# Token mixing: four real tiles in plain form, the other eight in block products of 48 matmuls

## The edit

Four of the six real tiles (chunks 0, 1, 3, 4 of each batch) stay in plain form: 192 matmuls. The real chunks 2 and 5 join the six imaginary ones as a fourth tile of each block product: 48 matmuls a product, 336 in all. The block operands grow from 11 to 14 jobs. T1 and T2 (four each) follow the splits of tiles 7 to 10, T3 those of tiles 15 to 18, T4 those of tiles 19 to 22. The low halves of the jobs A11A12 (four) and A22 (two) are no longer subtracted on GpSimd: ScalarE writes the negated high half, and a DMA that GpSimd issues adds the raw block to it. There are six staging buffers in place of nine, as T2 takes part of their room.

```diff
-    SPARE = 5
+    SPARE = 2
...
-        wtok = at("wtok", [P, CHUNKS, 2, S], F32R, at_tok)
-        aop = at("aop", [P, 4, CHUNKS // 2, 2, HALF], F32R, at_tok + CHUNKS * 2 * S * 4)
-        spare = at("spare", [P, SPARE, S], F32, at_wc)
+        KT, PLAIN = 4, (0, 1, 3, 4)
+        wtok = at("wtok", [P, len(PLAIN), 2, S], F32R, at_tok)
+        aop = at("aop", [P, 4, KT, 2, HALF], F32R, at_tok + len(PLAIN) * 2 * S * 4)
+        t2_out = at("t2_out", [P, KT, D], F32, at_wc)
+        spare = at("spare", [P, SPARE, S], F32, at_wc + KT * D * 4)
...
+        aop_added = [sem(f"aop_added{n}") for n in range(6)]
...
-        add_weights("mix", [(rows(w_tok_rT, n), wtok[:, n, 0, :], wtok[:, n, 1, :]) for n in range(CHUNKS)])
+        add_weights("mix", [(rows(w_tok_rT, c), wtok[:, n, 0, :], wtok[:, n, 1, :]) for n, c in enumerate(PLAIN)])
...
-        THIRD = CHUNKS // 2
-        A11A12, S2S1, S3S4, A22 = 0, THIRD, 2 * THIRD, 3 * THIRD
+        A11A12, S2S1, S3S4, A22 = 0, KT, 2 * KT, 3 * KT
         JOBS = A22 + 2
+        BY_DMA = [A11A12 + c for c in range(KT)] + [A22, A22 + 1]
+
+        def operand_done(job):
+            if job in BY_DMA:
+                return aop_added[BY_DMA.index(job)], 16
+            return aop_ready, job - S2S1 + 1
...
-        def cut(n, first_half, last_half):
-            return rows(w_tok_iT, n)[:, first_half * HALF:(last_half + 1) * HALF]
+        def cut(n, second, first_half, last_half):
+            w, c = (w_tok_iT, n + second * 3) if n < 3 else (w_tok_rT, 2 + second * 3)
+            return rows(w, c)[:, first_half * HALF:(last_half + 1) * HALF]
 
...
-        for n in range(CHUNKS):
-            add_load(("weight", n), [weights[n][1]], (w_ready, n + 1), n % STAGE)
-        for c, buf in enumerate((2, 3, 0)):
-            add_load(("job", A11A12 + c), [cut(c, 0, 0), cut(THIRD + c, 0, 0)], (aop_ready, A11A12 + c + 1), buf)
-        for c, (w, v_buf) in enumerate(((4, 5), (6, 7), (8, 1))):
-            add_load(("job", S2S1 + c), [cut(c, 0, 1)], (aop_ready, S2S1 + c + 1), w)
-            add_load(("beside", S2S1 + c), [cut(THIRD + c, 1, 1)], (s1_ready, c + 1), v_buf)
-        for c, (w, v_buf) in enumerate(((2, 3), (0, 5), (7, 1))):
-            add_load(("job", S3S4 + c), [cut(c, 0, 1)], (aop_ready, S3S4 + c + 1), w)
-            add_load(("beside", S3S4 + c), [cut(THIRD + c, 0, 1)], (s4_ready, c + 1), v_buf)
-        add_load(("job", A22), [cut(THIRD, 1, 1), cut(THIRD + 1, 1, 1)], (aop_ready, A22 + 1), 4)
-        add_load(("job", A22 + 1), [cut(THIRD + 2, 1, 1)], (aop_ready, A22 + 2), 6)
-        for n in range(CHUNKS, len(weights)):
+        for n in range(len(PLAIN)):
+            add_load(("weight", n), [weights[n][1]], (w_ready, n + 1), n)
+        for c in range(KT):
+            add_load(("job", A11A12 + c), [cut(c, 0, 0, 0), cut(c, 1, 0, 0)], operand_done(A11A12 + c), c)
+        for c, (w, v_buf) in enumerate(((4, 5), (0, 1), (2, 5), (3, 1))):
+            add_load(("job", S2S1 + c), [cut(c, 0, 0, 1)], operand_done(S2S1 + c), w)
+            add_load(("beside", S2S1 + c), [cut(c, 1, 1, 1)], (s1_ready, c + 1), v_buf)
+        for c, (w, v_buf) in enumerate(((4, 5), (0, 1), (2, 5), (3, 1))):
+            add_load(("job", S3S4 + c), [cut(c, 0, 0, 1)], operand_done(S3S4 + c), w)
+            add_load(("beside", S3S4 + c), [cut(c, 1, 0, 1)], (s4_ready, c + 1), v_buf)
+        for c, buf in enumerate((5, 1)):
+            add_load(("job", A22 + c), [cut(2 * c, 1, 1, 1), cut(2 * c + 1, 1, 1, 1)], operand_done(A22 + c), buf)
+        for n in range(len(PLAIN), len(weights)):
             add_load(("weight", n), [weights[n][1]], (w_ready, n + 1), n % STAGE)
...
+            if job >= A22:
+                return aop[:, 2, 2 * (job - A22):2 * (job - A22) + 2, low, :]
             slot = 2 if S2S1 <= job < S3S4 else 0
-            return aop[:, slot:slot + 2, job % THIRD, low, :]
+            return aop[:, slot:slot + 2, job % KT, low, :]
 
...
-                return [(zr[:, b * CHUNKS + c, :], (zr_ready, b * CHUNKS + c + 1)) for c in range(CHUNKS)]
+                return [(zr[:, b * CHUNKS + c, :], (zr_ready, b * CHUNKS + c + 1)) for c in PLAIN]
...
-        def im(k, second, b):
-            return b * CHUNKS + second * THIRD + k
+        def z(k, second, b):
+            part, c = (zi, k + second * 3) if k < 3 else (zr, 2 + second * 3)
+            return part[:, b * CHUNKS + c, :]
+
+        def made(k, second, b):
+            return (zi_ready, b * CHUNKS + k + second * 3 + 1) if k < 3 else (zr_ready, b * CHUNKS + 2 + second * 3 + 1)
+
+        def t1_out(k):
+            return zr[:, PLAIN[k], :]
+
+        def t3_out(k):
+            return zr[:, CHUNKS + PLAIN[k], :]
 
         def right(product, k):
             def block(second, b):
-                c = im(k, second, b)
-                return zi[:, c, :], (zi_ready, c + 1)
+                return z(k, second, b), made(k, second, b)
             return {1: block(0, 0), 2: block(1, 0), 3: block(1, 1),
-                    5: (zr[:, k, :], (t1_ready, k + 1)),
-                    6: (zr[:, THIRD + k, :], (t2_ready, k + 1)),
-                    7: (zr[:, CHUNKS + k, :], (t3_ready, k + 1)),
-                    4: (zr[:, CHUNKS + THIRD + k, :], (t4_ready, k + 1))}[product]
+                    5: (t1_out(k), (t1_ready, k + 1)),
+                    6: (t2_out[:, k, :], (t2_ready, k + 1)),
+                    7: (t3_out(k), (t3_ready, k + 1)),
+                    4: (z(k, 1, 0), (t4_ready, k + 1))}[product]
...
-            p = add_phase("tok", b, [right(product, k) for k in range(THIRD)], DT, "dve", bank0)
+            p = add_phase("tok", b, [right(product, k) for k in range(KT)], DT, "dve", bank0)
...
-                        pe.wait_ge(aop_ready, p.job0 + (k // 2 if p.product == 4 else k) + 1)
+                        pe.wait_ge(*operand_done(p.job0 + (k // 2 if p.product == 4 else k)))
...
-                if n == YDEAD:
-                    act.wait_ge(zr_ready, NCH)
-                    act.wait_ge(zi_ready, NCH)
                 if n == first["ch"]:
-                    act.wait_ge(aop_ready, JOBS)
+                    act.wait_ge(split_lo, PRODUCT_TILE0 + 3 * KT)
+                    act.wait_ge(*operand_done(S3S4 + KT - 1))
+                    act.wait_ge(*operand_done(A22))
+                    act.wait_ge(*operand_done(A22 + 1))
...
+                if job == A11A12:
+                    act.wait_ge(zr_ready, NCH)
+                    act.wait_ge(zi_ready, NCH)
...
+                if job in BY_DMA:
+                    act.activation(operand_tile(job, 1), raw(job), ACT.Copy, scale=-1.0)
                 act.activation(operand_tile(job, 0), raw(job), ACT.Copy).then_inc(aop_hi_ready, 1)
...
-            then = {6: A11A12, 7: A11A12 + 1, 8: A11A12 + 2, 9: S2S1, 10: S2S1 + 1, 11: S2S1 + 2,
-                    22: S3S4, 23: S3S4 + 1, 24: S3S4 + 2, 25: A22, 26: A22 + 1}
+            then = {4: (A11A12, A11A12 + 1), 5: (A11A12 + 2, A11A12 + 3),
+                    6: (S2S1,), 7: (S2S1 + 1,), 8: (S2S1 + 2,), 9: (S2S1 + 3,),
+                    19: (S3S4,), 20: (S3S4 + 1,), 21: (S3S4 + 2,), 22: (S3S4 + 3,), 23: (A22,), 24: (A22 + 1,)}
             for p, until in zip(phases, split_until):
                 while r < until:
                     split(r)
                     if r in then:
-                        operand(then[r])
+                        for job in then[r]:
+                            operand(job)
...
             def t1(k):
 
                 dve.wait_ge(split_lo, k + 1)
-                dve.tensor_tensor(zr[:, k, :], zi[:, im(k, 0, 1), :], zi[:, im(k, 0, 0), :], ALU.subtract).then_inc(t1_ready, 1)
+                dve.wait_ge(*made(k, 0, 1))
+                dve.tensor_tensor(t1_out(k), z(k, 0, 1), z(k, 0, 0), ALU.subtract).then_inc(t1_ready, 1)
 
             def t2(k):
 
-                dve.wait_ge(split_lo, THIRD + k + 1)
+                if k == 0:
+                    dve.wait_ge(theta_done, NCH)
                 dve.wait_ge(t1_ready, k + 1)
-                dve.tensor_tensor(zr[:, THIRD + k, :], zi[:, im(k, 1, 1), :], zr[:, k, :], ALU.subtract).then_inc(t2_ready, 1)
+                dve.wait_ge(*made(k, 1, 1))
+                dve.tensor_tensor(t2_out[:, k, :], z(k, 1, 1), t1_out(k), ALU.subtract).then_inc(t2_ready, 1)
 
             def t3(k):
 
-                dve.wait_ge(split_lo, CHUNKS + k + 1)
-                dve.tensor_tensor(zr[:, CHUNKS + k, :], zi[:, im(k, 1, 1), :], zi[:, im(k, 0, 1), :],
-                                  ALU.subtract).then_inc(t3_ready, 1)
+                dve.wait_ge(split_lo, KT + k + 1)
+                dve.tensor_tensor(t3_out(k), z(k, 1, 1), z(k, 0, 1), ALU.subtract).then_inc(t3_ready, 1)
 
             def t4(k):
 
-                dve.wait_ge(split_lo, CHUNKS + THIRD + k + 1)
+                dve.wait_ge(split_lo, PRODUCT_TILE0 + KT + k + 1)
                 dve.wait_ge(t2_ready, k + 1)
```

(40 more changed lines are left out.)

## The computation

```python
# attention with decay gives x: B=2, S=768, D=512
theta = x @ w_theta
zr, zi = x * cos(theta), x * sin(theta)
y = einsum('ts,bsd->btd', w_tok_r, zr) + einsum('ts,bsd->btd', w_tok_i, zi)
u = x + y
u = u + maximum(u @ w_ch, 0)
# then a gated layer: w_in, gelu, norm, w_sg over tokens, w_out
```

## Baseline

| what | value |
|---|---|
| median of 3 runs | 375.96 us (375.4 to 377.0) |
| profiled execution | 375.42 us, its span 373.6 us |
| PE busy | 362.3 us (97%) |
| DVE busy | 226.6 us (61%) |
| ACT busy | 139.1 us (37%) |
| POOL busy | 141.9 us (38%) |
| chain that ended last | PE 74%, POOL 11%, issue 7%, DVE 4% |

### One profiled run, no edit

How to read it: one execution, slowest core, us unless ns; L and a number is a source line. 1 busy time by engine, 2 the same in 40 slices (tenths; PEclk the granted TensorE clock), 3 DMA queues, 4 the chain that set the end, 5 groups by cost and what they waited for, 6 DMA issues and landing times.

```text
span 373.6 us, 6127 instructions
## 1 busy us (share of the span) xinstructions
PE 362.3 (97%) x2454; PEld 337.8 (90%) x2454; DVE 226.6 (61%) x314; ACT 139.1 (37%) x227; POOL 141.9 (38%) x102
## 2 busy tenths in 40 slices
PE   6899999999999997999999999999999999999996
PEld 5678777778999997999999998998899999999996
DVE  3847967774799899679855451542451148266514
ACT  1557566578522301355342521463327111102100
POOL 4457965424896793087051510137015000000000
PEclk9999999999999998999999999999999999999999
DMA  8974645510392400032111410005000000000304
GB/s 293 391 241 127 187 143 176 199 52 0 98 324 72 139 5 2 0 114 71 41 58 57 128 42 2 0 19 178 2 0 3 0 2 0 2 0 0 145 26 168
DMA packets 17451, 32.73 MB, mean 88 GB/s; under 512 B 2064, under 2 KB 5776, under 8 KB 17424
## 3 DMA queue, kind: packets, MB, share of 16 engines
q1 hardware_dynamic: 16848, 31.73, 25.5%
q10 hardware_dynamic: 576, 0.63, 0.5%
HBM read 29.20 MB, written 3.15 MB: 87 GB/s over the span
## 4 chain that ended last, share of the span: by engine, by line
PE 74%; POOL 11%; issue 7%; DVE 4%; ACT 2%; DMA 1%; ACTq 0%; POOLq 0%; DVEq 0%
PE bank L546 46%; PE ypair L546 15%; PE bank L517 6%; POOL aop L1004 3%; POOL wtok L999 2%; PE ypair L491 2%; POOL qs L973 2%; PE bank L450 2%; POOL ks L985 1%; DVE zr L843 1%; POOL spare L1012 1%; DMA qdec<-in_q_decay 1%; POOL spare L1014 1%; PE ypair L481 1%; PE bank L504 1%
## 5 line engine op out<-in xcount | busy, mean ns | idle before, releaser
L546 PE MATMUL bank<-aop,ring 128*128 128x384 f32 x198 | 36.9, 343 | 2.9 <-DVE x L926 2.9
L546 PE MATMUL bank<-wtok,ring 128*128 128x384 f32 x216 | 39.5, 335 | 0.1
L546 PEld LDWEIGHTS bank<-aop,ring 128*128 128x128 f32 x198 | 35.8, 195 | 3.2 <-issue 3.2
L546 PE MATMUL bank<-wsg_hi,ring 128*128 128x384 f32 x144 | 38.3, 334 | 0.0
L546 PEld LDWEIGHTS bank<-wtok,ring 128*128 128x128 f32 x216 | 37.6, 188 | 0.5 <-DVE ring L827 0.4
L827 DVE TENSOR_TENSOR ring<-zr,ring 128x512 fp32r<-128x512 f32 x24 | 33.1, 1414 | 5.2 <-ACT ring L688 4.8
L827 DVE TENSOR_TENSOR ring<-x,ring 128x768 fp32r<-128x768 f32 x16 | 18.0, 1136 | 22.1 <-ACT ring L688 22.1
L688 ACT ACTIVATE ring<-x 128x768 fp32r<-128x768 f32 x16 | 13.4, 844 | 36.1 <-PE bank L546 36.1
L546 PEld LDWEIGHTS bank<-wsg_hi,ring 128*128 128x128 f32 x144 | 26.2, 188 | 0.0
L992 POOL TENSOR_TENSOR zr<-xn,cos 128x512 f32<-128x512 f32 x12 | 17.4, 1451 | 22.5 <-ACT cos L678 22.5
L546 PE MATMUL bank<-ring,wch_hi 128*128 128x384 f32 x96 | 24.4, 334 | 0.0
(11 more groups left out here) (133 smaller groups left out, 880.3 us busy)
## 6 DMA issues: line engine op xcount, KB each, us to landing
q_in<-in_qT SPq DMA_DIRECT2D x12, 256.0 KB, 4.6
kT_in<-in_kT SPq DMA_DIRECT2D x12, 256.0 KB, 5.0
v_in<-in_v SPq DMA_DIRECT2D x12, 256.0 KB, 3.7
outT<-x SPq DMA_DIRECT2D x16, 192.0 KB, 1.9
k_in<-in_k SPq DMA_DIRECT2D x11, 256.0 KB, 5.6
stage<-in_w_tok_rT SPq DMA_DIRECT2D x6, 384.0 KB, 6.3
stage<-in_w_sgT SPq DMA_DIRECT2D x6, 384.0 KB, 3.1
stage<-in_w_in SPq DMA_DIRECT2D x8, 256.0 KB, 2.7
```

What stands on the lines that cost most here:

```text
L546: mm = pe.matmul(banks[p.bank0 + n][:, 0:cols], still[a], move[w], start=(k == 0 and j == 0 and (p.name != "tok" or p.fresh)), stop=(k == ...
```

## Expected

TensorE was taken to bound the kernel, waiting for VectorE in mid-mixing. The first product 9.9 us earlier with 14.7 us more matmuls behind it gave 4.8 us later, plus 1 us for a late tile: 381.5 us, range 377.5 to 387.

## Measured

Slower: a run takes 2.8% more time than it did.

The changed kernel takes 386.1 us (median of 4 runs, 384.59 to 388.18) against 375.68 us for the kernel before: a ratio of 1.0285 (95% interval 1.0211 to 1.0358). The profiled execution took 384.86 us, its span 383.1 us. It is slower, as forecast, and 4.6 us above the forecast 381.5, inside the range.

What follows compares the result with a forecast made beforehand.

Steps and rivals of the forecast that it cites:

- The pace: Mixing: matmuls keep the plain part's 0.174 us each, so 84 more behind the first product's start take 14.7 us.
- a late tile in the products: Block products: VectorE has 4 T operations and 3 splits more, so 1 us was added for a late tile.
- the sum: Mixing: first product 9.9 us earlier, 84 more matmuls (14.7 us) behind it, 4.8 us later; plus 1 us.

## Looking back

### Why the prediction was right in direction and short in size

**The main cause.** The change takes 12 of 540 matmuls away, 2.1 us at 0.174 us each, but it asks for the block operands 15 us earlier, and the three other engines, each going through its list in order, do not have them ready. TensorE's waits in the mixing grew from 2.9 to 12.8 us, and the first product, at a lower granted clock after its wait, lost 2.9 us (48 matmuls in 11.26 us, 8.35 at full pace) against 1.6 before (16 in 4.42 us, 2.8 at full pace). In sum: 9.9 of waits and 1.3 of clock, less 2.1 of matmuls, is 9.1 of the 9.6 us by which the mixing became longer (98.5 to 108.1 us). Behind the mixing the profiled executions took 185.6 us both before and after.

**The largest wait: 8.4 us before the first product.** Predicted was one of about 10 us, by a chain through four lists in order: the last zr at 98.2 us, ScalarE's copies, GpSimd free at about 106, four rounds of sums, ScalarE's split of tile 10 behind them, VectorE's split, T1, T2 and bank additions behind that, the first product at about 133. The trace has 98.2, 105.8, the split at 127.86 (predicted 127.9) and the product at 133.80. That the split came so close is in part luck: each round was put at 5.9 us, and the first three took 7.7 (with 1.94 us of waiting for a staging buffer that a DMA still read, which the prediction did not see), 4.9 and 5.7. With only the order of ScalarE's list changed, so that the splits stand before three of the sum jobs, the product began at 126.19 us after a wait of 0.84. With T1 and T2 (VectorE's differences for the products) cut to 4 columns instead, 9.95 us of work to 4.43, it still waited 7.13 us. With the low halves subtracted on GpSimd again, in place of the accumulating DMAs, it waited 9.08. So the chain of lists makes this wait, and neither VectorE's own load nor the DMAs do. The plain part was predicted to end at 123 us and ended at 125.4, after small waits (1.03 and 0.90 us) that the prediction did not see. They were free, as the product waited anyway.

**The matmuls.** The pace held: 84 more matmuls behind the first product's start, 14.6 us. The first product began 9.05 us earlier (9.9 predicted).

**What was mis-sized.** The prediction added 1 us for a late tile in the products. It should have been 2.46 us of waiting in the fourth product and 1.3 us more of the lower clock than before, and the clock had no term in the sum at all. With the 0.85 us by which the first product began later than predicted, these are most of the difference between the 5.8 us that the sum gives and the 9.6 us by which the mixing became longer. (375.96 and 5.8 are 381.8, not 381.5; and the median execution lay 1.2 us above the profiled one.) With T4, VectorE's last four differences, moved behind four later tiles the wait in the fourth product went and the kernel took 381.77 us.

**What the prediction left unsaid.** It read as if the first wait were nearly the whole loss. It is not: with ScalarE's sum jobs moved behind its splits, the first product gained 7.6 us, but 3.7 of them were gone again by the end of the mixing, with waits of 0.89, 3.76 and 2.10 us behind its start, and the kernel took 383.74 us. The wait of 2.10 us came through an accumulating DMA: ScalarE's first copy of w_ch waited 4.62 us for it, and a split stood behind that copy. With the sum jobs, T4 and the copies of w_ch all moved the kernel took 380.52 us, still a ratio of 1.0124. What was left was a wait of 3.79 us in the third product and 24 matmuls that took 6.78 us in place of 4.40. There VectorE works at half its rate: T3 (four more differences) and the splits take 1.50 us each beside GpSimd's sums of 1.46 us, and 0.68 alone. When S3 and S4 on GpSimd were all but left out too, VectorE went to 0.68 us, the wait vanished, the mixing took 96.2 us and the kernel 373.56 us (ratio 0.9956). That is 2.3 us less mixing than before the change, about the 2.1 us that 12 fewer matmuls are worth, but not through them alone: TensorE waited 3.7 us in it (2.9 before the change) and lost nothing to the clock (1.6 before). So the supply of operands is what hides the saving; that it can be had with all of GpSimd's sums in place is not shown.

In the Trainium skill, the page "SBUF — State Buffer", section "Who interferes with whom", says that a VectorE instruction with two SBUF inputs contends with a GpSimd instruction that reads SBUF, and that the order of issue decides who blocks. The traces agree that they contend: subtractions with both inputs in SBUF go from 0.68 to 1.50 us, and to 2.3 us beside low halves of 768 columns, while the bank additions, with one input in PSUM, stay at 0.55 us. Which of the two blocked the other is not shown here.

**What stays open.** Leaving out S3 and S4 speeds up VectorE and also shortens GpSimd's own list. That the sharing alone makes the third product's wait is read from the traces: GpSimd's next jobs began only 1.6 us earlier, and the chain behind the wait held VectorE's operations alone from 117 to 153 us. It was not tried apart. Nor is it shown how much GpSimd's low halves, by slowing VectorE to 2.3 us an operation, add to the wait in the fourth product beside T4's place. An order of the three lists that keeps all the work and hides it was not looked for.

### What to carry to other kernels

A saving on the engine that bounds a stage is worth nothing if it also shortens the time in which the others must prepare the next stage: write down when each operand must be ready, follow it back through every in-order list, and count what stands in front of it. When one wait is cured, look for the next in the same supply line before counting the gain. Two-input elementwise work on VectorE beside a busy GpSimd is to be priced at the duration of GpSimd's operation, not at its own: here 1.50 us beside sums of 1.46 and 2.3 us beside low halves of 2.2, against 0.68 alone.

### What the runs showed of the hardware

- TensorE's granted clock fell with the longer waits. In the kernel before it was 0.66 over the 4.42 us behind a wait of 2.89 us; after the change it was 0.74 over the wait of 8.40 us and again over the first product behind it, and with the lists of ScalarE and VectorE both changed 0.62 over the 6.78 us behind 3.79 us. Behind waits of 0.84 to 1.04 us, and behind one of 2.10 us, the pace stayed at full speed; behind 2.46 us it stayed in one profile (12 matmuls in 2.35 us) and fell in another (3.64 us). A wait so cost up to 2.9 us more than itself.
- An accumulating DMA of 384 KB from SBUF to SBUF held GpSimd for 1.2 us and landed after 5.7 us (median of five); the staging buffer that it reads is held for so long, which once cost GpSimd 1.94 us.
- VectorE and GpSimd go in step: GpSimd's own sums take 1.01 us alone and 1.46 us beside VectorE. Even a VectorE subtraction of 4 columns went from 0.15 to 0.97 us.
